# Splitting expert weights on two engines instead of three, in two halves over two token tiles

## The chip, the core and the metric

The kernel runs on one core of one Trainium2 chip. TensorE (PE in the profile) multiplies, VectorE (DVE), ScalarE (ACT) and GpSimd (POOL) work on elements, SyncE (SP) issues most of the DMAs. All engines run their own instruction streams in order and meet at semaphores. The metric is the device time of one execution in microseconds; less is better.

## What is computed

Three stages follow one another: linear attention with decay over 1536 tokens of 512 numbers, a dense two-layer network, and a network of 8 experts of which each token uses the one that a gate picks.

```python
x = attention(q, k, v, lam)                     # [1536, 512], blocks of 64 in the reference
h = np.maximum(x @ w_in, 0.0)                   # w_in [512, 2048]
x = (h * h) @ w_out                             # w_out [2048, 512]
e_idx = np.argmax(x @ w_gate, axis=1)           # 8 experts
for e in range(8):
    mask = e_idx == e
    h = np.maximum(x[mask] @ w1[e], 0.0)        # w1[e] [512, 1024]
    out[mask] = gate_w[mask, None] * eom[mask, e, None] * (h @ w2[e])   # w2[e] [1024, 512]
```

With the reference's inputs the gate gives the experts 180, 334, 245, 166, 121, 47, 176 and 267 tokens. In tiles of 128 that is 2, 3, 2, 2, 1, 1, 2 and 3, 16 tiles in all, counted here from 0. Experts are counted from 0 too: tile 9 is all that expert 4 has, and tile 10 all that expert 5 has.

## The kernel before

**Numbers in two parts.** Every matrix product is made of three products of rounded parts: a number is cast to a high part (float32r), the low part is what is left when the high part is subtracted, and high*high, high*low and low*high are added up in PSUM. So every weight has to be split before TensorE may use it: a cast (ScalarE) and then a subtraction with two inputs in SBUF. For the weights of an expert that is 8 pieces of 128x1024 numbers. Pieces 0 to 3 are `w1` (a quarter of its rows each), pieces 4 to 7 are `w2`. J is 4 and PIECES is 8 in the code.

**Stages.** The attention works through 12 units. The dense network takes three blocks of 512 tokens; in each, steps `kt` from 0 to 15 multiply up (12 matmuls into bank 0 or 1), and two steps later the product goes down (12 matmuls into banks 4 to 7). ScalarE and VectorE turn each product of an up step into the two parts of its squared relu: relu (ACT), square (DVE), cast (ACT), subtraction (DVE). A routing stage then sorts the tokens by expert with small operations, most of them on VectorE in one chain, and ends in a list of tokens for each tile. GpSimd gathers the rows of a tile from DRAM by that list (`xs`, four buffers), and later scatters the tile's result. A loop over tiles follows.

**A tile.** TensorE multiplies up the first half (12 matmuls), half of the second (6), transposes the first half of `h2`, does the other 6, transposes the next tile's `xs`, and then multiplies down: 3 matmuls, a transpose of the second half of `h2`, 21 matmuls. In between ScalarE and VectorE take relu, cast and subtract (`e_relu`, `e_hThi`, `e_hTlo`, `xsThi_ok`, `xsTlo_ok`). At the end VectorE scales the tile's result into `y2` (`e_y`), which the scatter and the next tile's first down matmul wait for.

**Splitting the experts' weights.** `raw_e` holds the unsplit pieces of one expert and `wexp` the split ones of two, in the room of the dense network's weights `win` and `wout`. SyncE loads a piece of the next expert once the piece that lay there is split. Expert 0 is split at the end of the dense network and during the routing, with all its low parts on GpSimd (`split_first`). Expert e+1 is split in the first tile of expert e: the casts on ScalarE (`split_piece`), the low parts of pieces 0, 2 and 5 on VectorE (`DVE_LO`), and those of pieces 1, 3, 4, 6 and 7 on GpSimd (`split_next`). The flag for a tile that begins an expert is read from the small table `split_i` into a register of each engine. Before the first tile of an expert TensorE waits for the low parts of pieces 0 to 3, and before its down matmuls for the rest (`elo_dve`, `elo_pool`, `elo_first`).

The names in the profile are those of the program: `wexp<-raw_e,wexp` is a low part, `wexp<-raw_e` a cast of a weight piece.

## Time and profile before

| | us |
|---|---|
| three runs: median (lowest to highest) | 588.93 (588.39 to 589.44) |
| the profiled execution: span from its first to its last instruction | 587.1 |
| median of the runs less that span (what lies around it) | 1.8 |
| attention, until the first matmuls of the dense network that don't belong to it | 0 to 73.4 |
| dense network | 73.4 to 344.6 |
| routing and the first gather, until the first expert matmul | 344.6 to 369.8 |
| 16 expert tiles | 369.8 to 579.2 |
| last scale, scatter and end | 579.2 to 587.1 |

The page of the profile gives no other time of its execution than the span, so the profiled execution's own time is taken as that span and the 1.8 us around it. All times further down are counted from the start of the span. A row of the chain names the work that ended last at each moment; a row of a timeline is one instruction, or several alike ("x4"), with the idle time of its engine before it and who ended that in square brackets.

### The profile page before, as it was taken

How to read it: one execution, taken by the hardware profiler on the slowest of the kernel's cores; microseconds unless marked ns; L12 is line 12 of the kernel's file. 1: busy time of each engine (PE TensorE's matmuls, PEld its weight loads, DVE VectorE, ACT ScalarE, POOL GpSimd, SP SyncE). 2: the span in 40 equal slices, each digit the busy share in tenths (PEclk: the TensorE clock that was granted, in tenths of full speed). 3: DMA queues.
4: the chain of work that ended last, by engine and by line, in shares of the span. 5: the costliest groups of instructions: out<-in, count | busy, mean ns of one | idle time of the engine just before them, and what ended most of it. 6: DMA issues, size and time to landing. Idle time of an engine off the chain costs nothing.

```text
span 587.1 us, 9398 instructions
## 1 busy us (share of the span) xinstructions
PE 550.1 (94%) x2971; PEld 456.5 (78%) x2972; DVE 264.3 (45%) x406; ACT 203.6 (35%) x314; POOL 172.6 (29%) x119
## 2 busy tenths in 40 slices
PE   6899999999999999999999974999999999489994
PEld 5788888888888878888887863788888888378883
DVE  3777764544332322233231258445245446954222
ACT  1122344434232222222222272626254638542120
POOL 2544000000000000000000074868448669966100
PEclk8799999999999999999999995999999999989999
DMA  8977343323010000050004054675517465561000
GB/s 165 195 153 151 96 127 107 102 78 90 20 71 1 0 2 1 1 214 0 0 0 143 0 185 130 189 268 184 198 62 276 146 226 196 202 239 54 7 36 2
DMA packets 68239, 63.33 MB, mean 108 GB/s; under 512 B 41231, under 2 KB 50447, under 8 KB 68178
## 3 DMA queue, kind: packets, MB, share of 16 engines
q1 hardware_dynamic: 65570, 55.36, 31.8%
q0 software_dynamic: 2640, 7.61, 3.8%
q8 instruction: 15, 0.25, 0.2%
q14 instruction: 14, 0.11, 0.1%
HBM read 56.40 MB, written 7.60 MB: 109 GB/s over the span
## 4 chain that ended last, share of the span: by engine, by line
PE 87%; DVE 4%; issue 3%; DMA 2%; POOL 2%; ACT 1%; DVEq 0%; SPq 0%; POOLq 0%; ACTq 0%
PE bank L995 22%; PE bank L1074 21%; PE bank L1200 14%; PE bank L1213 14%; PE bank L958 6%; DVE wexp L914 2%; PE bank L1030 2%; PE bank L1039 2%; PE bank L980 2%; PE bank L1019 2%; POOL wexp L426 1%; DMA xs<-x_rows,slot_tok 1%; DMA dmask<-decay_rows 1%; PE bank L1084 1%; DMA lam_sb<-in_lam 0%
## 5 line engine op out<-in xcount | busy, mean ns | idle before, releaser
L995 PE MATMUL bank<-x,win 128*128 (+1 forms) x576 | 139.2, 392 | 0.0
L1074 PE MATMUL bank<-wout,hsplit 128*128 128x512 f32 x576 | 137.4, 389 | 0.0
L1074 PEld LDWEIGHTS bank<-wout,hsplit 128*128 128x128 f32 x576 | 108.1, 188 | 22.5
L995 PEld LDWEIGHTS bank<-x,win 128*128 128x128 f32 x576 | 107.2, 188 | 22.5 <-issue 0.2
L1200 PE MATMUL bank<-wexp,xsT 128*128 x384 | 96.2, 400 | 9.1 <-DVE wexp L914 8.2
L426 POOL TENSOR_TENSOR wexp<-raw_e,wexp 128x1024 fp32r<-128x1024 f32 x8 | 18.9, 2388 | 282.5 <-ACT wexp L539 282.4
L443 POOL TENSOR_TENSOR wexp<-raw_e,wexp 128x1024 f32 x35 | 94.1, 2715 | 11.7 <-ACT wexp L541 10.0
L1213 PE MATMUL bank<-wexp,h2T 128*128 x384 | 95.9, 398 | 1.3 <-DVE h2T L919 1.3
L1200 PEld LDWEIGHTS bank<-wexp,xsT 128*128 128x128 f32 x384 | 72.1, 192 | 24.1 <-issue 9.7
L1213 PEld LDWEIGHTS bank<-wexp,h2T 128*128 128x128 f32 x384 | 70.0, 188 | 14.4 <-issue 1.5
L771 DVE TENSOR_TENSOR hsplit<-sq_h,hsplit 128x512 fp32r<-128x512 f32 x48 | 33.2, 692 | 83.2 <-ACT hsplit L558 83.0
L766 DVE TENSOR_TENSOR sq_h<-bank,relu_h 128x512 f32<-128x512 f32 x48 | 33.2, 691 | 79.5 <-ACT relu_h L549 79.5
L541 ACT CAST wexp<-raw_e 128x1024 f32 x56 | 56.1, 1049 | 23.0 <-PE bank L1213 19.1
L558 ACT CAST hsplit<-sq_h 128x512 fp32r<-128x512 f32 x48 | 29.8, 621 | 88.1 <-PE bank L1074 84.2
L549 ACT ACTIVATE relu_h<-bank 128x512 f32<-128x512 f32 x48 | 28.7, 598 | 83.0 <-PE bank L995 82.9
L914 DVE TENSOR_TENSOR wexp<-raw_e,wexp 128x1024 f32 x21 | 45.9, 2193 | 9.7 <-ACT wexp L541 9.7
L919 DVE TENSOR_TENSOR h2T<-bank,h2T 128x512 fp32r<-128x512 f32 x32 | 22.1, 691 | 46.0 <-ACT h2T L629 37.7
L471 POOL DMA_INDIRECT out<-y,slot_tok x16 | 16.4, 1025 | 69.7 <-DVE y L942 67.3
L942 DVE TENSOR_SCALAR y<-bank,slot_scale 128x512 f32<-128x512 f32 x16 | 12.0, 749 | 47.7 <-PE bank L1213 47.7
L625 ACT ACTIVATE h<-bank 128x512 f32<-128x512 f32 x16 | 9.6, 598 | 55.5 <-PE bank L1200 55.5
L433 POOL DMA_INDIRECT xs<-x_rows,slot_tok x17 | 18.5, 1088 | 11.4 <-DVE slot_tok L885 7.4
L405 POOL TENSOR_TENSOR kdec<-qkv,dmask 128x512 f32<-128x512 f32 x10 | 10.6, 1059 | 33.0 <-PE bank L1039 23.1
(148 smaller groups left out, 456.0 us busy)
## 6 DMA issues: line engine op xcount, KB each, us to landing
raw_e<-in_moe_w SPq DMA_DIRECT2D x64, 512.0 KB, 4.0
raw_in<-in_moe_w_in SPq DMA_DIRECT2D x16, 256.0 KB, 3.0
raw_out<-in_moe_w_out SPq DMA_DIRECT2D x16, 256.0 KB, 2.7
qkv<-in_q SPq DMA_DIRECT2D x12, 256.0 KB, 3.3
qkv<-in_k SPq DMA_DIRECT2D x12, 256.0 KB, 4.3
qkv<-in_v SPq DMA_DIRECT2D x12, 256.0 KB, 4.6
x_rows<-y_sb SPq DMA_DIRECT2D x12, 256.0 KB, 2.2
dmask<-decay_rows SPq DMA_DIRECT2D x4, 128.0 KB, 3.5
```

What stands on the lines that cost most here:

```text
L443: nc.gpsimd.tensor_tensor(buf[:, :, 1, cols], raw_e[:, i:i + 1, :], buf[:, :, 0, cols].bitcast(F32), ALU.subtract).then_inc(elo_pool, 1)
L541: nc.scalar.copy(wexp[:, bass.ds(e % 2, 1), 0, cols], raw_e[:, i:i + 1, :]).then_inc(ehi, 1)
L549: nc.scalar.activation(relu_h[:, :], bank[kt % 2][:, :], ACT.Relu).then_inc(relu_ok, 1)
L558: nc.scalar.copy(hsplit[:, kt % 2, 0, :], sq_h[:, :]).then_inc(hhi_ok, 1)
L766: nc.vector.tensor_tensor(sq_h[:, :], bank[kt % 2][:, :], relu_h[:, :], ALU.mult).then_inc(sq_ok, 1)
L771: nc.vector.tensor_tensor(hsplit[:, kt % 2, 1, :], sq_h[:, :], hsplit[:, kt % 2, 0, :].bitcast(F32), ALU.subtract).then_inc(hlo_ok, 1)
L914: nc.vector.tensor_tensor(buf[:, :, 1, cols], raw_e[:, i:i + 1, :], buf[:, :, 0, cols].bitcast(F32), ALU.subtract).then_inc(elo_dve, 1)
L958: last = nc.tensor.transpose(bank[bk][:, g * P:(g + 1) * P], src[:, g * P:(g + 1) * P], ident[:, :])
L995: last = nc.tensor.matmul(bank[kt % 2][:, :], win[:, a, j, kt * P:(kt + 1) * P], x[:, blk, c, j, :], start=(j == 0 and (a, c) == THREE[0]) ...
L1074: last = nc.tensor.matmul(bank[4 + r][:, :], hsplit[:, kt % 2, a, r * P:(r + 1) * P], wout[:, c, kt, :], start=(kt == 0 and (a, c) == THRE ...
L1200: ins = nc.tensor.matmul(bank[1 + half][:, :], xsT[:, a, j, :], wts[:, :, c, lo:lo + HALF].rearrange("p o f -> p (o f)"), start=(j == 0 an ...
L1213: ins = nc.tensor.matmul(bank[5][:, :], h2T[:, a, kt, :], wts[:, :, c, lo:lo + DM].rearrange("p o f -> p (o f)"), start=(kt == 0 and (a, c ...
```

## The change

- GpSimd splits nothing any more. It gathers, scatters, and builds the constants and the decayed keys of the attention as before.
- All low parts are made by VectorE, all casts by ScalarE.
- `win`, `wout` and `wexp` are laid out by step, so that a piece of an expert covers two steps of the dense network's weights, and can be written as soon as these two steps are done with for the last time. In the last block of the dense network, after the steps in `FIRST_AT`, all of expert 0 is split into the room of `win`, and after the steps in `SECOND_AT` pieces 0 to 3 of expert 1 into that of `wout`. Pieces 4 to 7 of expert 1 follow during the routing (casts) and before and after its last steps (low parts).
- In the tile loop there are two flags. A tile that begins an expert e (`begins`, only where e is 1 to 6) splits pieces 4 to 7 of expert e+1; a tile whose successor begins one (`ends`) splits pieces 0 to 3 of expert e+2, into the room of `w1` of the expert whose last tile it is. With the tiles of this input, tiles 2, 5, 7, 9, 10 and 11 begin and tiles 1, 4, 6, 8, 9 and 10 end.
- The relu of the second half and the scaling into `y2` go from VectorE to ScalarE, so that `e_y` now comes from ScalarE, after the casts of `ends`.
- SyncE's loads follow the new order; tables of the routing move to other room in SBUF.

```diff
-    DVE_LO = (0, 2, 5)
-    POOL_LO = tuple(i for i in range(PIECES) if i not in DVE_LO)
+    FIRST_AT = (1, 3, 5, 7, 12, 13, 14, 15)
+    SECOND_AT = (4, 6, 8, 10)
-        win = at("win", [P, 2, J, F1], F32R, win_at)
-        wout = at("wout", [P, 2, KT, DM], F32R, wout_at)
+        win = at("win", [P, KT, 2, J, P], F32R, win_at)
+        wout = at("wout", [P, KT, 2, DM], F32R, wout_at)
-        wexp = at("wexp", [P, 2, 2, PIECES * PW], F32R, win_at)
+        wexp = at("wexp", [P, 2, PIECES, 2, PW], F32R, win_at)
...
-            for i in range(PIECES):
+            def load_first(i):
                 sp.wait_ge(logit_mm, i // (PIECES // (NB - 1)) + 1)
                 load_piece(0, i)
+
+            def load_second(i):
+                sp.wait_ge(e0lo, i + 1)
+                load_piece(1, i)
+
+            for i in range(J):
+                load_first(i)
+            for i in range(J):
+                load_second(i)
+            for i in range(J, PIECES):
+                load_first(i)
+            for i in range(J, PIECES - 2):
+                load_second(i)
             for r in range(BT):
                 store_rows(NB - 1, r)
-            for i in range(PIECES):
-                sp.wait_ge(elo_first, i + 1)
-                load_piece(1, i)
+            for i in range(PIECES - 2, PIECES):
+                load_second(i)
             with sp.Fori(2, E) as e:
                 for i in range(PIECES):
...
+                    sp.wait_ge(elo, PIECES * (e - 1) + i + 1)
                     load_piece(e, i)
...
-            for i in range(PIECES - 2):
-                split_first(i)
...
             def tile(t):
-                flag = pool.value_load(split_i[0:1, t:t + 1], min_val=0, max_val=1)
-                with pool.If(flag > 0):
-                    split_next(pool.value_load(exp_i[0:1, t:t + 1], min_val=0, max_val=E - 2))
                 if t + RING < NT:
...
+            def split_second(i):
+
+                act.wait_ge(raw_e_in[i], 32)
+                if i < PIECES - 1:
+                    act.wait_ge(down_mm, (KT - 1) * (NB - 1) + 2 * i + 2)
+                else:
+                    act.wait_ge(y_mm, BT * NB)
+                nc.scalar.copy(wexp[:, 1, i, 0, :], raw_e[:, i, :]).then_inc(ehi, 1)
...
+                    if last and kt in FIRST_AT:
+                        split_first(FIRST_AT.index(kt))
+                    if last and kt in SECOND_AT:
+                        split_second(SECOND_AT.index(kt))
...
+                        with act.If(begins > 0):
+                            act.wait_ge(e_down, t + 1)
+                            split_piece(e + 1, J)
+                        act.wait_ge(e_up[0], t + 1)
+                        nc.scalar.activation(h2[:, 0:HALF], bank[1][:, :], ACT.Relu).then_inc(e_relu[0], 1)
+                        with act.If(begins > 0):
+                            split_piece(e + 1, J + 1)
...
+                        with act.If(ends > 0):
+                            for n in range(J):
+                                split_piece(e + 2, n)
+                        act.wait_ge(e_down, t + 2)
+                        if not (first and p < 2):
+                            act.wait_ge(tile_out[p % 2], 16 * (2 * i + p // 2))
+                        scale = slot_scale[:, t:t + 1] if first else slot_scale[:, bass.ds(t, 1)]
+                        nc.scalar.activation(y2[:, p % 2, :], bank[5][:, :], ACT.Copy, scale=scale).then_inc(e_y, 1)
...
-                        with dve.If(flag > 0):
-                            split_piece(e + 1, 0)
+                        with dve.If(begins > 0):
+                            split_piece(e + 1, J)
                         low_part(h2T[:, 1, 0:K2 // 2, :], heads(3), h2T[:, 0, 0:K2 // 2, :], e_hThi[0], t + 1, e_hTlo[0])
-                        dve.wait_ge(e_up[1], t + 1)
-                        nc.vector.tensor_scalar(h2[:, HALF:F2], bank[2][:, :], 0.0, None, ALU.max).then_inc(e_relu[1], 1)
+                        with dve.If(begins > 0):
+                            split_piece(e + 1, J + 1)
+                            split_piece(e + 1, J + 2)
+                        low_part(h2T[:, 1, K2 // 2:K2, :], heads(4), h2T[:, 0, K2 // 2:K2, :], e_hThi[1], t + 1, e_hTlo[1])
                         low_part(xsT[:, 1], heads(0), xsT[:, 0], xsThi_ok, t + 2, xsTlo_ok)
-                        low_part(h2T[:, 1, K2 // 2:K2, :], heads(4), h2T[:, 0, K2 // 2:K2, :], e_hThi[1], t + 1, e_hTlo[1])
...
+                        with dve.If(begins > 0):
+                            split_piece(e + 1, J + 3)
+                        with dve.If(ends > 0):
+                            for n in range(J):
+                                split_piece(e + 2, n)
+
+            for i in range(J, J + 2):
+                split_second(i)
             low_part(xsT[:, 1], heads(0), xsT[:, 0], xsThi_ok, 1, xsTlo_ok)
             dve.wait_ge(scale_mm, 1)
             nc.vector.tensor_copy(slot_scale[:, :], bank[6][:, 0:NTAB]).then_inc(scales_ok, 1)
-            dve.wait_ge(scales_ok, 1)
+            for i in range(PIECES - 2, PIECES):
+                split_second(i)
...
-                        pe.wait_ge(elo_dve, len(DVE_LO) * e + sum(n < J for n in DVE_LO))
-                        pe.wait_ge(elo_pool, len(POOL_LO) * e + sum(n < J for n in POOL_LO))
+                        pe.wait_ge(elo, PIECES * e + J)
```

How the change moves instructions is shown at two places. The first is GpSimd in its first tile. `ISA` and the loads of `split_i` and `exp_i` are register work; five low parts stood between the flag and the gather (one of them is shown):

```order
L459 TENSOR_LOAD split_i
L459 ISA x2
L460 COMPARE_AND_BRANCH
L461 TENSOR_LOAD exp_i
...
L443 TENSOR_TENSOR wexp<-raw_e,wexp 128x1024
...
L433 DMA xs<-x_rows,slot_tok 128x512
L471 DMA out<-y_75,slot_tok 1536x512
```

After the change GpSimd goes from the end of the routing into its tiles with these rows:

```order
L431 DMA xs<-x_rows,slot_tok 128x512 x4
L442 TENSOR_LOAD ends_i
L442 ISA x2
L431 DMA xs<-x_rows,slot_tok 128x512
L454 DMA out<-y_75,slot_tok 1536x512
```

The low parts, the flag and the branch are gone from GpSimd, and only the gather and the scatter of each tile are left.

The second place is ScalarE at the end of a tile and the start of the next. Before, it ended with the cast of the second half of `h2` and, in a tile with the flag, the last four casts:

```order
L633 CAST xsT<-bank 128x512
L635 CAST h2T<-bank 128x512
L636 COMPARE_AND_BRANCH
...
L541 COPY wexp<-raw_e 128x1024
...
L636 UNCONDITIONAL_BRANCH
L616 REGISTER_ALU
L616 COMPARE_AND_BRANCH
```

After the change the casts of `ends` (L638; the first of four is shown) stand before the scaling into `y_75`, and three loads of table words come before the next tile's first cast and its relu:

```order
L638 COMPARE_AND_BRANCH
...
L535 COPY wexp<-raw_e 128x1024
...
L645 ACTIVATE y_75<-bank,slot_scale 128x512
...
L612 TENSOR_LOAD split_i
L614 TENSOR_LOAD split_i
L616 TENSOR_LOAD exp_i
L618 COMPARE_AND_BRANCH
...
L535 COPY wexp<-raw_e 128x1024
L618 UNCONDITIONAL_BRANCH
L622 ACTIVATE h_77<-bank 128x512
```

The scaling has moved from VectorE to a place behind ScalarE's casts, and one more table word is read between it and the relu that TensorE waits for.

## Rows read from the trace of the kernel before

**Rows 1.** The page's head: span and number of instructions.

```profile
span 587.1 us, 9398 instructions
```

**Rows 2.** Chain of work that ended last, 479 to 545 us: start, us, what.

```profile
481.21 4.08 PE bank L1200 x18
...
503.78 11.45 DVE wexp L914
...
515.52 6.18 PE bank L1200 x18
...
529.92 4.09 PE bank L1200 x18
```

**Rows 3.** Stretches, tiles 10 and 11: busy us by engine, granted clock, DMA share, GB/s.

```profile
493.54:515.52 21.98, 12.51 (x60) 9.88 (x60) 20.65 (x9) 12.13 (x14) 21.35 (x10) 0.93 0.55 198
515.52:529.92 14.40, 14.40 (x61) 11.84 (x62) 6.54 (x8) 8.04 (x10) 9.52 (x6) 0.86 0.68 243
```

**Rows 4.** Timeline: low parts on VectorE and GpSimd, in tiles 2 and 10.

```profile
397.00 1.22 DVE L914 TENSOR_TENSOR wexp<-raw_e,wexp 128x1024 f32 x1 [1.17 <-ACT wexp L541]
...
502.46 11.68 POOL L443 TENSOR_TENSOR wexp<-raw_e,wexp 128x1024 f32 x5
...
503.78 11.44 DVE L914 TENSOR_TENSOR wexp<-raw_e,wexp 128x1024 f32 x1
```

**Rows 5.** Timeline of the routing: VectorE and GpSimd.

```profile
350.67 4.74 POOL L426 TENSOR_TENSOR wexp<-raw_e,wexp 128x1024 fp32r<-128x1024 f32 x2
...
350.80 2.40 DVE L813 TENSOR_TENSOR onehot<-logits,r_mx 128x96 f32<-128x96 f32 x1
353.24 2.28 DVE L814 TENSOR_TENSOR onehot<-onehot,desc 128x96 f32<-128x96 f32 x1
...
356.02 0.25 DVE L817 TENSOR_TENSOR onehot<-desc,r_w 128x96 f32<-128x96 f32 x1
...
362.79 1.36 POOL L433 DMA_INDIRECT xs<-x_rows,slot_tok  x1 [7.39 <-DVE slot_tok L885]
```

**Rows 6.** Groups of instructions by line, 366 to 587 us: mean ns of one.

```profile
L541 ACT CAST wexp<-raw_e 128x1024 f32 x56 | 56.1, 1049 | 23.0 <-PE bank L1213 19.1 <-issue 2.9 <-DMA raw_e<-in_moe_w 0.9
...
L942 DVE TENSOR_SCALAR y<-bank,slot_scale 128x512 f32<-128x512 f32 x16 | 12.0, 749 | 47.7 <-PE bank L1213 47.7
```

**Rows 7.** Timeline of the dense network's last block: idle gaps of ScalarE and VectorE.

```profile
290.10 0.60 ACT L549 ACTIVATE relu_h<-bank 128x512 f32<-128x512 f32 x1 [2.03 <-PE bank L995]
...
290.73 0.69 DVE L766 TENSOR_TENSOR sq_h<-bank,relu_h 128x512 f32<-128x512 f32 x1 [1.79 <-ACT relu_h L549]
```

**Rows 8.** ScalarE's sequencer from tile 9 to 10: lines L616 and L620, 489 to 498 us.

```profile
L616 ACTq MOVE  x1: 29/29/29, 489.8 to 489.8; - x1
...
L620 ACTq COMPARE_BRANCH  x1: 34/34/34, 491.2 to 491.2; - x1
```

**Rows 9.** Timeline of ScalarE: the first casts of tile 10.

```profile
493.80 2.00 ACT L541 CAST wexp<-raw_e 128x1024 f32 x2 [0.66 <-PE bank L1213]
```

**Rows 10.** Timeline of tile 1, a tile without splits of its own.

```profile
382.58 4.25 PE L1200 MATMUL bank<-wexp,xsT 128*128 x18
...
386.66 0.60 PE L958 MATMUL bank<-ident,h 128*128 128x128 f32 x4
...
388.86 0.96 PE L1213 MATMUL bank<-wexp,h2T 128*128 x3
```

**Rows 11.** Loads of expert weights: the page's DMA issues, and one stretch of 4 us.

```profile
raw_e<-in_moe_w SPq DMA_DIRECT2D x64, 512.0 KB, 4.0
...
382.00:386.00 4.00, 4.00 (x20) 3.30 (x19) 3.22 (x2) 0.87 (x2) 4.00 (x3) 1.00 0.95 365
```

**Rows 12.** Timeline: two gathers of GpSimd, the second beside VectorE's low parts.

```profile
388.55 0.96 POOL L433 DMA_INDIRECT xs<-x_rows,slot_tok  x1 [0.16 <-issue]
...
494.43 5.84 DVE L914 TENSOR_TENSOR wexp<-raw_e,wexp 128x1024 f32 x2
...
499.35 1.78 POOL L433 DMA_INDIRECT xs<-x_rows,slot_tok  x1 [0.16 <-issue]
```

More of the change, by code:

```diff
@@ L65, in at, with size @@
             return nc.alloc_sbuf_tensor_at(name, shape, dt, offset=offset)
-        def size(shape):
-            n = 4
+        def size(shape, dt=F32):
+            n = 2 if dt == BF16 else 4
             for s in shape[1:]:
@@ L79, in new @@
         def new(name, shape, dt=F32):
-            return at(name, shape, dt, region(size(shape)))
+            return at(name, shape, dt, region(size(shape, dt)))
         def carve(start, limit):
@@ L452, in _ @@
                 gather(t)
-            for i in range(PIECES - 2, PIECES):
-                split_first(i)
             pool.wait_ge(tabs_ok, 1)
@@ L778, in mlp @@
                         block_logits(blk - 1, logits[:, bass.ds(BT * (blk - 1), BT), :])
+                    if last and kt in FIRST_AT:
+                        split_first(FIRST_AT.index(kt))
+                    if last and kt in SECOND_AT:
+                        split_second(SECOND_AT.index(kt))
                 if not first:
@@ L924, in expert_tiles @@
                     with dve.If(nt > t):
[L925 removed]
+                        begins = dve.value_load(split_i[0:1, t:t + 1] if first else split_i[0:1, bass.ds(t, 1)],
+                                                min_val=0, max_val=1)
+                        ends = dve.value_load(split_i[0:1, t + 1:t + 2] if first else split_i[0:1, bass.ds(t + 1, 1)],
                                               min_val=0, max_val=1)
```

182 lines of the change are left out of this document (78 added, 104 removed).

## The prediction

> **What bounds the kernel now.** I read the page's head and slices first, then the chain that ended last, then the stretches that the chain does not give to TensorE. Nearly all of the 587.1 us [rows 1] is TensorE at its matmuls, so a change that leaves the matmuls alone, as this one does, can only win back gaps of TensorE or open new ones. There are two large gaps that GpSimd's low parts have to do with.
>
> The first is in tile 10. The chain gives a tile from its first matmul to the next tile's: tile 9 begins at 481.21, tile 10 at 493.54, so tile 9 takes 12.33 us, like the undisturbed ones. Tile 10 lasts until 515.52 and tile 11 until 529.92 [rows 2, 3]: 21.98 and 14.40 us. In tile 10 the chain leaves TensorE for one VectorE instruction of 11.45 us, a low part of a weight piece [rows 2]. The same instruction takes 1.22 us in tile 2. In tile 10 it begins while GpSimd runs five low parts back to back, 11.68 us in one stretch, and it ends 1.1 us after that stretch does [rows 4]. So it ran in the last 1.1 us, and waited before. Experts 4 and 5 have one tile each, so that splits of a whole expert follow tile by tile and GpSimd is never through in time; everywhere else it has two tiles. Tile 11 is long because TensorE's clock was down after the gap: 0.86 granted on the mean, and 18 matmuls in 6.18 us where 4.09 are usual [rows 2, 3].
>
> The second is in the routing, where a chain of VectorE operations leads to the first gather. Two of them take 2.40 and 2.28 us; one of the same form and size takes 0.25 us a little later, when GpSimd is idle. The two fill the time of two low parts of GpSimd, from 350.67 to 355.41, and the second ends 0.1 us after them [rows 5]. The gather waits for the last of that chain (7.39 us of idle time before it, ended by `slot_tok`), and the tile loop, which begins at 369.8, waits for the gather [rows 5]. The chain view names GpSimd's low parts and a nameless stretch there; the gather's own row is the better witness.
>
> **The change, part by part.**
>
> *GpSimd splits nothing.* Routing: 2.40 + 2.28 - 2 x 0.25 = **4.2 us** less, if all that follows just moves up [rows 5]. Other ends stay clear of it: ScalarE has fewer casts there than before (four instead of five after the last rows are transposed), and VectorE's low parts come after the tables.
>
> *Tile 10 and 11* return to 12.33 us: 21.98 + 14.40 - 2 x 12.33 = **11.7 us** less [rows 2, 3], the clock's share in it 2.1.
>
> *The splits move into the dense network's last block:* twelve casts of 1.05 us and twelve low parts of 1.22. Each step has a gap before ScalarE's relu (2.03 us) and before VectorE's square (1.79) in which these engines wait for TensorE or for each other [rows 4, 6, 7]; one split fits in each, and one is all that a step gets. So this costs nothing. Were the cover gone, it would be 12 x (1.05 + 1.22) = 27 us at most; TensorE asks for a square only two steps later, so that a late one has more room than the gap shows. A gain is excluded: the block can't be shorter than its matmuls, which these splits don't touch.
>
> *Relu and scaling go to ScalarE:* the relu takes the place of one on VectorE; the dense network's, of the same size, takes 0.60 on ScalarE [rows 7]. After the last tile the scaling of 0.75 on VectorE [rows 6] is on the path; at the price of that relu it is **0.15 less**.
>
> *What a tile that begins an expert now pays.* ScalarE's sequencer waits for the last down matmul, issues the scaling, then reads three table words, and only then issues the first cast, behind which the relu stands. Two such words took from 489.8 to 491.2 [rows 8], 1.4 us, hidden then behind casts; three make 2.1. They are now behind a wait that ends with the tile, so nothing hides them: before, with the words read early, the first cast came 0.26 us after tile 10's start at 493.54 [rows 2, 3, 9]. So it starts some 2.4 to 2.5 us into the tile, takes 1.05, and the relu 0.6: done at 4.15. TensorE wants it for its transposes at 386.66 - 382.58 = 4.08 us into a tile [rows 10]. That is 0.1 late, and each later step that alternates with a cast slips a little more. Bounds: nothing, if the words are read faster or earlier, and 1.05, a cast, if the relu comes behind all of it. I take 0.3, near the lower end, since in the rows the two times nearly meet. Six tiles begin an expert: **+1.8**, between 0 and 6.3.
>
> *Tiles 9 and 10 begin and end an expert:* eight casts and four or five other ScalarE steps, 8 x 1.05 + 5 x 0.6 = 11.4 us of 12.33, and on VectorE 8 x 1.22 + 3 x 0.69 = 11.8 [rows 4, 6, 7]. Both fit, with no slack for a wait. The next tile's first low part waits behind four others. Bounds 0 and, say, one cast and one low part each, 2.3: I take 0.5 for each of the two: **+1.0**, between 0 and 4.6.
>
> *Loads.* A new expert in every tile asks for 8 x 0.52 MB in 12.33 us, 340 GB/s; one stretch of the trace moved 365 [rows 11]. Loads are asked for when the piece of the expert before is split, most of a tile ahead of 4.0 us to landing, so I put nothing down.
>
> *GpSimd's gathers and scatters beside VectorE's many low parts.* A gather takes 0.96 us alone; one that began 0.92 us before VectorE's low parts ended took 1.78 [rows 12], so it was held up by what was left of them. By this row each gather or scatter may wait up to a low part, and a low part perhaps for a gather. Gathers are four tiles ahead and scatters one, so this is hidden; were a low part held by 1 us in tiles 10 and 11, it would be inside the bounds just given. The Trainium skill (SBUF — State Buffer, Who interferes with whom) infers that a two-input VectorE instruction does not keep GpSimd from writing descriptors, because it takes only the read side that they share; by that, the gather's 0.8 us would be something else and nothing would ever be held up here. The row speaks against it, at least for these gathers, which read their index from SBUF; the sum is the same by both, only the upper bound falls by 2 us with the rule.
>
> **Sum:** -4.2 - 11.7 - 0.15 + 1.8 + 1.0 = -13.25. The profiled execution spans 587.1 us, so 573.85 after. The median of the runs is 588.93, 1.8 over that span: **575.7 us**.
>
> **Rivals.**
>
> 1. *VectorE and ScalarE become the bound wherever an expert begins.* For it: the sums of 11.4 and 11.8 of 12.33 us, in order and tied to each other, and the words behind a wait. Against it: only two tiles are that full. At 1.05 for each of six tiles and 2.3 for each of two, +10.9 instead of +2.8: 583.8; halfway, 579.7. Chance 0.2, with all from 577.5 up to 584.
> 2. *VectorE's waits go on,* held by gathers, scatters or by something that only looks like GpSimd's low parts. For it: two GpSimd instructions a tile remain. Against it: the ends coincide to 0.1 us in the routing. If the gap of tiles 10 and 11 stayed by half, 5.9 us come back: 581.6. Chance 0.05.
> 3. *All is won and the words cost nothing.* For it: in the rows the relu is only 0.1 us late, and a few tenths earlier it would be in time. Against it: the words do stand behind the wait. The sum without its two plus terms: 572.9. Chance 0.15, with all from 571 to 573.5.
> 4. *Slower.* The scaling into `y2` now stands behind four casts that wait for their loads, and TensorE's first down matmul of the next tile waits for it. For it: nothing else stands between them, so a late load is paid in full. TensorE asks 388.86 - 382.58 = 6.28 us into the tile. The casts begin when these first down matmuls (0.96), the transposes (0.60), their cast (0.6) and one cast of a piece (1.05) are done, 9.5 us into a tile of 12.33, and take 4.2, so they end 1.4 us into the next, the scaling at 2.0 [rows 6, 7, 10]: 4.3 us of slack. To eat the gain of 16.05, loads would have to come 4.3 + 16.05 / 6 = 7.0 us late at each of the six changes. Against it: with 4.0 us to landing and loads a tile ahead this is far off. At 8 us late each time it ends at 572.9 + 6 x 3.7 = 595.1. Chance 0.03.
>
> **How the numbers follow.** The forecast, 573.5 to 577.5, has 0.57; with the others that makes 1. The range runs from 571, where everything is won and a little more, to 582, which takes in rival 1 past its middle and rival 2; it leaves out about one case in ten. A measurement of this kernel tells 0.2% (1.2 us) from no change, and only rival 4 or an accident like it comes near that: faster 0.95, same 0.02, slower 0.03.
>
> **What would show it.** Routing: no operation of 96 numbers over 0.5 us, and the first expert matmul near 365.6 instead of 369.8. Tiles: sixteen of 12.3 to 12.7 us, the ones that begin an expert the longer ones; no low part over about 2.3 us. ScalarE: the first cast of such a tile some 2.5 us into it. Last block of the dense network: as long as before. The forecast is wrong if tile 10 or 11 still shows a gap of several us, if tiles 2, 5 and 7 lose over 1 us each, or if the routing's gain is given back before the first tile.

## The result and the profile after

The changed kernel takes **574.03 us** (median of 4 runs, 571.83 to 575.58) beside 589.18 (4 runs, 588.39 to 590.43): a ratio of 0.9743, 95% interval 0.9717 to 0.9769, or 15.2 us less. The forecast was 575.7.

The profiled execution took 571.83. This is the page's span. Line numbers in rows are from here on those of the kernel that the row is from.

```profile
span 570.1 us, 9273 instructions
```

The span is 17.0 us shorter than in [rows 1]. Both spans are cut here at the same events: the end of the dense network's last matmul, the first expert matmul, the end of the last one.

| stretch | before, us | after, us | difference | forecast |
|---|---|---|---|---|
| to the end of the dense network | 344.74 | 342.39 | -2.35 | 0 |
| routing | 25.09 | 20.73 | -4.36 | -4.2 |
| sixteen tiles | 209.34 | 199.02 | -10.32 | -8.9 (-11.7 + 1.8 + 1.0) |
| tail | 7.90 | 7.97 | +0.07 | -0.15 |

The first line is not the change's (below); without it 14.6 us are won, where 13.25 were forecast.

The chain of work that ended last (start, us, what) shows the end of the dense network and then tiles, each from its first 18 matmuls to the next such row: here tiles 0, 2, 5, 6, 10, 11, 12 and 13 begin, in this order.

```profile
339.89 2.50 PE bank L1099 x11
...
363.12 4.38 PE bank L1225 x18
...
388.07 4.09 PE bank L1225 x18
392.16 0.44 PE bank L983 x4
...
425.01 4.08 PE bank L1225 x18
429.10 0.66 PE bank L983 x4
...
431.58 0.83 PE bank L1238 x3
...
437.64 4.08 PE bank L1225 x18
441.72 0.44 PE bank L983 x4
...
487.58 4.08 PE bank L1225 x18
...
500.22 4.08 PE bank L1225 x18
...
512.84 4.08 PE bank L1225 x18
...
525.18 4.09 PE bank L1225 x18
```

Tile 10 takes 12.64 us and tile 11 12.62, where [rows 3] had 21.98 and 14.40; the 11.45 us of VectorE and the slow 18 matmuls of [rows 2] are gone. Tile 5, which begins an expert, takes 12.63 us, and tile 12, which doesn't, 12.34. The 0.3 us can be read in the chain: TensorE's four transposes of tile 5 take 0.66 us of the chain instead of the 0.44 of tile 6, and a little later three down matmuls take 0.83 instead of some 0.73. The first and larger part is TensorE waiting for ScalarE's relu, as its weight loads for these transposes (PEld) say in the timeline:

```profile
429.10 0.42 PEld L983 LDWEIGHTS bank<-ident,h 128*128 128x128 f32 x4 [0.43 <-ACT h L622]
```

Tiles 7 and 9 are alike (12.68 and 12.61 from first matmul to first matmul). Tile 2 begins an expert too, but has the 0.44 of an undisturbed tile.

The timeline of VectorE and of GpSimd in the routing answers to [rows 5]: the two operations on `onehot` take 0.25 and 0.26 us instead of 2.40 and 2.28, and the first gather starts 13.9 us behind the end of the dense network instead of 18.05.

```profile
348.46 0.25 DVE L839 TENSOR_TENSOR onehot<-logits,r_mx 128x96 f32<-128x96 f32 x1
348.75 0.26 DVE L840 TENSOR_TENSOR onehot<-onehot,desc 128x96 f32<-128x96 f32 x1
...
356.29 1.36 POOL L431 DMA_INDIRECT xs<-x_rows,slot_tok  x1 [299.85 <-DVE slot_tok L911]
```

The timeline of ScalarE shows why a tile that begins an expert is 0.3 us longer, and why tile 2 isn't. First tile 2 (begins at 388.07), then tile 5 (at 425.01):

```profile
388.11 0.69 ACT L645 ACTIVATE y<-bank,slot_scale 128x512 f32<-128x512 f32 x1 [0.42 <-PE bank L1238]
390.07 1.05 ACT L535 CAST wexp<-raw_e 128x1024 f32 x1 [1.27 <-issue]
391.02 0.59 ACT L622 ACTIVATE h<-bank 128x512 f32<-128x512 f32 x1
...
425.22 0.69 ACT L645 ACTIVATE y<-bank,slot_scale 128x512 f32<-128x512 f32 x1 [0.59 <-PE bank L1238]
427.50 1.05 ACT L535 CAST wexp<-raw_e 128x1024 f32 x1 [1.59 <-issue]
428.46 0.59 ACT L622 ACTIVATE h<-bank 128x512 f32<-128x512 f32 x1
```

Between the scaling into `y2` (L645) and the first cast, ScalarE runs nothing for 1.27 and 1.59 us, and no engine or transfer is named as releaser, only "issue": these are the table words. In tile 5 the cast starts 2.49 us into the tile (worked out: 2.4 to 2.5) and the relu is done 4.04 us into it. The transposes that read it begin 3.92 us into an undisturbed tile by their own row (in tile 6 at 441.56, the tile at 437.64), so the relu is 0.12 us late; the chain's row for them says 441.72 because it counts them only from the end of the matmuls before, which they overlap. In tile 2 cast and relu come 0.5 us earlier, and that is enough: the first four tiles are written out with fixed table addresses, the others compute them from the loop's index.

The stretch views of the dense network's last block and of tiles 10 and 11 (busy us of PE, PEld, DVE, ACT, POOL, then the granted clock, DMA share, GB/s):

```profile
305.00:342.40 37.40, 37.40 (x168) 29.95 (x167) 15.33 (x19) 13.36 (x20) 0.00 (x0) 1.00 0.24 89
...
487.58:500.22 12.64, 12.61 (x61) 10.16 (x61) 11.16 (x12) 10.80 (x15) 3.66 (x2) 1.00 0.98 352
500.22:512.84 12.62, 12.60 (x62) 10.16 (x61) 9.47 (x10) 7.59 (x11) 3.66 (x2) 1.00 0.26 89
```

TensorE is busy all of the 37.40 us while the splits run beside it. Tile 10, the full one, has VectorE at 11.16 and ScalarE at 10.80 of 12.64 us, and is no longer than tile 11 with less to do.

**The 2.35 us that are not the change's.** They come from the first 45 us, in the attention, whose instructions the change does not touch. The stretch of 5 to 45 us, first in the kernel before, then in the changed one:

```profile
5.00:45.00 40.00, 35.67 (x336) 31.09 (x336) 25.76 (x48) 7.03 (x12) 14.58 (x16) 0.87 0.96 180
```

```profile
5.00:45.00 40.00, 36.95 (x360) 32.21 (x360) 27.27 (x51) 7.62 (x13) 15.39 (x17) 1.00 0.97 186
```

In this execution of the changed kernel TensorE's clock was never lowered there (1.00, 2.4 GHz throughout), in that of the kernel before it was 0.87 on the mean. What counts is the clock from 16 to 22 us, where the attention's first units run: 0.58 on the mean before, 1.00 after. In a second profile of the same changed kernel (experiment e8) it was 0.72 there and the dense network ended at 343.75; in e12, which has the same attention, 0.67 and 344.45. So nearly all of the 2.35 us belongs to the execution and not to the kernel.

### The profile page after: what moved, and what is told of

Same layout as the page of the kernel before. It is cut to its first block, busy times and chain, and to the rows that moved or that the text cites. A ratio compares the mean times of both kernels' runs of the same rounds, so it can differ in the third digit from the quotient of the medians.

```text
span 570.1 us, 9273 instructions
## 1 busy us (share of the span) xinstructions
PE 548.1 (96%) x2971; PEld 454.2 (80%) x2972; DVE 265.6 (47%) x417; ACT 220.7 (39%) x346; POOL 62.0 (11%) x76
## 4 chain that ended last, share of the span: by engine, by line
PE 92%; DVE 3%; DMA 2%; issue 1%; ACT 1%; SPq 0%; POOL 0%; DVEq 0%; ACTq 0%; POOLq 0%
PE bank L1020 23%; PE bank L1099 23%; PE bank L1238 16%; PE bank L1225 15%; PE bank L983 6%; PE bank L1055 2%; PE bank L1005 2%; PE bank L1064 2%; PE bank L1044 2%; PE bank L1109 1%; DMA dmask<-decay_rows 1%; DMA lam_sb<-in_lam 1%; DMA decay_rows<-zrow 0%; DVE wexp L777 0%; DVE zrow L673 0%
## 5 line engine op out<-in xcount | busy, mean ns | idle before, releaser
L1225 PE MATMUL bank<-wexp,xsT 128*128 x384 | 94.2, 394 | 0.8 <-DVE xsT L942 0.8
L1225 PEld LDWEIGHTS bank<-wexp,xsT 128*128 128x128 f32 x384 | 70.8, 188 | 15.0 <-issue 1.0
L937 DVE TENSOR_TENSOR wexp<-raw_e,wexp 128x1024 f32 x48 | 56.4, 1221 | 10.2 <-ACT wexp L535 9.8
L535 ACT CAST wexp<-raw_e 128x1024 f32 x48 | 48.4, 1049 | 8.8 <-issue 8.7
L454 POOL DMA_INDIRECT out<-y,slot_tok x16 | 18.1, 1130 | 166.3 <-ACT y L645 166.3
L645 ACT ACTIVATE y<-bank,slot_scale 128x512 f32<-128x512 f32 x16 | 11.0, 689 | 41.7 <-PE bank L1238 41.7
L983 PEld LDWEIGHTS bank<-ident,h 128*128 128x128 f32 x128 | 15.6, 140 | 5.8 <-ACT h L622 2.2
L983 PE MATMUL bank<-ident,h 128*128 128x128 f32 x128 | 19.5, 274 | 0.1
L702 DVE TENSOR_TENSOR sc<-bank,dmask 128x512 f32<-128x512 f32 x24 | 15.5, 686 | 6.9 <-DMA dmask<-decay_rows 5.9
L492 ACT COPY kT<-bank 128x512 f32<-128x512 f32 x11 | 6.4, 586 | 31.3 <-PE bank L983 31.3
```

Source lines behind the costliest of these rows:

```text
L535: nc.scalar.copy(wexp[:, bass.ds(e % 2, 1), i, 0, :], raw_e[:, i:i + 1, :]).then_inc(ehi, 1)
L937: nc.vector.tensor_tensor(buf[:, :, 1, :], raw_e[:, i:i + 1, :], buf[:, :, 0, :].bitcast(F32), ALU.subtract).then_inc(elo, 1)
L983: last = nc.tensor.transpose(bank[bk][:, g * P:(g + 1) * P], src[:, g * P:(g + 1) * P], ident[:, :])
L1225: ins = nc.tensor.matmul(bank[1 + half][:, :], xsT[:, a, j, :], wts[:, :, j, c, lo:lo + HALF].rearrange("p o f -> p (o f)"), start=(j == 0 ...
```

## The experiments

Theory 1 is that of the prediction: a two-input VectorE instruction waits while GpSimd makes low parts, and the gain is the end of these waits. Theory 2, the rival, gives the gain to the new order: halves over two tiles, and the first expert inside the dense network. Where an effect of many us was asked for, one run stands beside one of the kernel before; where less counted, four or five runs stand beside nine.

**e1: GpSimd reads again.** The changed kernel, with two subtractions of constants on GpSimd behind each scatter. `link` waits for each before the next.

```diff
+        pool_pad = new("pool_pad", [P, 8, P])
...
+                wide = ident[:, :].unsqueeze(1).broadcast_to([P, 8, P])
+                for n in range(2):
+                    link(nc.gpsimd.tensor_tensor(pool_pad[:, :, :], wide, wide, ALU.subtract))
```

> The changed kernel, and in each tile after its scatter GpSimd makes two subtractions of 128x1024 numbers from constants in SBUF into a spare buffer that nobody reads, some 2.4 us each. Theory 1 (VectorE's two-input low parts and GpSimd instructions that read SBUF keep each other waiting, and that made both gaps): low parts that run at the same time take up to 2.4 us longer each, and the six tiles that begin an expert get 1 to 3 us longer, 6 to 18 us in all; tiles without low parts stay at 12.3 us. Theory 2 (the gaps came from the amount: a whole expert in one tile, on a slow GpSimd; the two engines do not hold each other): GpSimd is on nobody's path, low parts stay at 1.2 us and all tiles at 12.3 to 12.6 us.

Measured: 580.73 us (one run; 587.52 for the kernel before on the same chip). The tiles' sum is 205.1, 6.1 over the changed kernel's, and all of it lies in the six tiles that begin an expert, 13.5 to 13.7 us each, the lower end of what theory 1 expected; tiles without splits stay at 12.3. The timeline of GpSimd and VectorE in tile 5:

```profile
429.02 4.77 POOL L448 TENSOR_TENSOR pool_pad<-ident 128x1024 f32<-128x1024 f32 x2
...
430.14 1.90 DVE L944 TENSOR_TENSOR wexp<-raw_e,wexp 128x1024 f32 x1 [2.16 <-ACT wexp L542]
...
432.57 3.44 DVE L944 TENSOR_TENSOR wexp<-raw_e,wexp 128x1024 f32 x2
```

A low part that begins inside GpSimd's stretch takes 1.90 us instead of 1.22, the next two 3.44 instead of 2.35, and GpSimd's two subtractions, 3.90 us in the tile before, 4.77. So subtractions on GpSimd bring VectorE's waits back although the order is the new one. Theory 1 stands, theory 2 doesn't explain it.

**e2: GpSimd writes only.** The same with five fills of the spare room instead.

```diff
+                for n in range(5):
+                    link(nc.gpsimd.memset(pool_pad[:, :, :], 0.0))
```

> The same place and about the same time on GpSimd, but five fills of 128x1024 numbers (0.95 us each in the kernel before) instead of two subtractions: they write SBUF and read nothing. Theory 1 with the rule of the Trainium skill (SBUF — State Buffer, Who interferes with whom), by which a two-input VectorE instruction meets only a GpSimd instruction that reads SBUF: low parts 1.2 us, tiles as in the changed kernel, 12.3 to 12.6 us. A wider theory 1 (any GpSimd work holds VectorE): as with the subtractions, 6 to 18 us. Theory 2: nothing.

Measured: 575.25 us (one run, 587.52 before), tiles' sum 199.04, as in the changed kernel. The same place in tile 5:

```profile
427.44 5.04 POOL L447 MEMSET pool_pad<- 128x1024 f32 x5
...
428.61 1.23 DVE L943 TENSOR_TENSOR wexp<-raw_e,wexp 128x1024 f32 x1 [2.15 <-ACT wexp L541]
```

The low part lies inside 5.04 us of GpSimd's work and takes its 1.23. It is reading on GpSimd's side that holds VectorE, not work there as such. The Trainium skill (SBUF — State Buffer, Who interferes with whom) says just this, that a VectorE instruction with two SBUF inputs contends with a GpSimd instruction that reads SBUF and not with one that only writes it; both runs agree, 1.90 and 1.23 us.

**e11 and e12: with and without a break.** In e1 VectorE got its turn between two subtractions; in [rows 4] it waited through five low parts. The two kernels run the same four subtractions behind each scatter; e11 waits once at their end, e12 behind each.

```diff
+                wide = ident[:, :].unsqueeze(1).broadcast_to([P, 5, P])
+                for n in range(4):
+                    nc.gpsimd.tensor_tensor(pool_pad[:, n, :, :], wide, wide, ALU.subtract).then_inc(pool_step, 1)
+                steps[0] += 4
+                pool.wait_ge(pool_step, steps[0])
```

```diff
+                for n in range(4):
+                    link(nc.gpsimd.tensor_tensor(pool_pad[:, n, :, :], wide, wide, ALU.subtract))
```

> The changed kernel with four GpSimd subtractions of 128x640 (constants into spare room) after the scatter of every tile, back to back: one wait at the end of the four. At the price of the 128x1024 ones in the run with two, 1.93 us, each is about 1.2 us alone, four 4.8. Theory A (VectorE waits until a run of GpSimd's two-input instructions that stand ready one behind the other has ended, as in tile 10 of the kernel before): in tiles 2, 5, 7, 9, 10, 11 the first low part, which starts about 1 us into the run, takes 4 to 5 us instead of 1.22, these tiles grow by 2 to 4 us each over the changed kernel's 12.6, and GpSimd's four stay at 4.8. Theory B (VectorE waits for the one that is running, and then has its turn): low parts up to 2.4 us, GpSimd's four stretched to 6 or more, tiles + 1 to 2 us, no different from the run with a wait behind each. Tiles without splits 12.3 by both.

> The same four subtractions, each waited for before the next one is issued. Both theories: VectorE gets in between two of them, low parts of up to 2.4 us and none longer, GpSimd's four stretched, the tiles that begin an expert + 1 to 2 us over the changed kernel's 12.6. If low parts of 4 us show here too, it is the number of subtractions and not the missing break between them.

Measured: 605.92 us without the breaks, 582.80 with them (one run each, 590.37 for the kernel before). Tile 5 in the timeline, first e11, then e12:

```profile
433.91 4.91 POOL L448 TENSOR_TENSOR pool_pad<-ident 128x640 bf16<-128x640 f32 x4
...
435.02 4.89 DVE L946 TENSOR_TENSOR wexp<-raw_e,wexp 128x1024 f32 x1 [2.13 <-ACT wexp L544]
...
440.76 1.64 PE L1247 MATMUL bank<-wexp,h2T 128*128 x3 [3.04 <-DVE h2T L951]
```

```profile
431.11 7.88 POOL L448 TENSOR_TENSOR pool_pad<-ident 128x640 bf16<-128x640 f32 x4
...
432.22 1.27 DVE L944 TENSOR_TENSOR wexp<-raw_e,wexp 128x1024 f32 x1 [2.14 <-ACT wexp L542]
```

Without a break GpSimd's four take 4.91 us, as if it were alone, and VectorE's low part, which starts 1.11 us into them, ends 1.09 us after them: it ran only then. With a break behind each, the low part takes 1.27, and it is GpSimd that is stretched, to 7.88 (5.28 in tile 6, where no low part runs beside them). The tiles that begin an expert take 15.8 to 19.5 us in e11 and 13.25 to 13.5 in e12, there a little less than the 13.6 to 14.6 expected. The low parts are as expected of theory A in e11, the tiles longer than the expected 14.6 to 16.6, since the clock fell behind the gap (0.90 in tile 5), which the expectation had left out.

**e3: is there room in the dense network?** The splits in its last block are made twice, the second into spare room.

```diff
+            def pad_cast(i):
+                act.wait_ge(pad_lo, pads[0])
+                pads[0] += 1
+                nc.scalar.copy(pad[:, :], raw_e[:, i, :]).then_inc(pad_hi, 1)
...
+            def pad_sub(i):
+                pads[0] += 1
+                dve.wait_ge(pad_hi, pads[0])
+                nc.vector.tensor_tensor(pad[:, :], raw_e[:, i, :], pad[:, :], ALU.subtract).then_inc(pad_lo, 1)
```

> The changed kernel with the splits in the last block of the dense network doubled: beside each of the twelve casts a second one of the same piece into a spare buffer, and beside each low part a second subtraction there. If the twelve splits are covered with room to spare, as predicted, the block stays as long as before to 0.3 us, even with two of each to a gap of 2.03 us on ScalarE and 1.79 on VectorE. If the cover is just enough or already used up, twelve steps lose up to 1.05 + 1.22 us each, up to 27 us; a loss of 2 us or more would say that the prediction's zero had no room.

Measured: 573.50 us (one run, 587.52 before). From its first to its last matmul the dense network takes 271.55 us, the changed kernel's 271.50 and that of the kernel before 271.56. The end of its last block:

```profile
305.00:343.80 38.80, 38.80 (x175) 31.11 (x174) 20.70 (x24) 18.59 (x25) 0.00 (x0) 1.00 0.24 86
```

VectorE has 20.70 us of work in these 38.80 and ScalarE 18.59, where the changed kernel has 15.33 and 13.36 in 37.40, and TensorE still has no gap. Twelve splits cost nothing, and twenty-four don't either.

**e4: only the routing's waits.** The kernel before, with two of the six early low parts of expert 0 moved behind the four gathers on GpSimd.

```diff
-            for i in range(PIECES - 2):
+            for i in range(J):
                 split_first(i)
...
-            for i in range(PIECES - 2, PIECES):
+            for i in range(J, PIECES):
                 split_first(i)
```

> The kernel before with one thing moved: GpSimd makes the low parts of pieces 4 and 5 of expert 0 after the first four gathers, with those of 6 and 7, and so is idle while VectorE makes the one-hot table of the routing. Theory 1: the two operations of 2.40 and 2.28 us take 0.25 each, and the first gather starts 4.2 us earlier after the end of the dense network; tile 0 then waits some 1 us for the late low parts, so that about 3 us are left at the end. Theory 2: the two operations stay long, or others in the chain take their time, and the gather starts when it did.

Measured: 593.78 us (one run, 587.52 before): slower. The routing did what theory 1 says: the two operations took 0.25 and 0.26 us, and it took 20.5 us instead of 25.09. But tile 0 took 23.2. The timeline of tile 0:

```profile
362.79 9.40 POOL L426 TENSOR_TENSOR wexp<-raw_e,wexp 128x1024 fp32r<-128x1024 f32 x4
...
367.46 10.40 DVE L914 TENSOR_TENSOR wexp<-raw_e,wexp 128x1024 f32 x1 [3.51 <-ACT wexp L541]
...
372.16 4.62 POOL L443 TENSOR_TENSOR wexp<-raw_e,wexp 128x1024 f32 x2
...
378.72 1.64 PE L1213 MATMUL bank<-wexp,h2T 128*128 x3 [7.60 <-DVE h2T L919]
```

GpSimd runs six low parts back to back until 376.78, and VectorE's low part, begun at 367.46 with four of the six still to run, ends 1.08 us after that. The expected gain forgot what the prediction says of tile 10: the moved low parts make the same wait where they are put. The 10.40 us were not foreseen; they are theory 1 at a third place.

**e5: only the loop's low parts.** The kernel before with all low parts of the loop on VectorE, a whole expert in one tile as before; the order and the routing are untouched.

```diff
-    DVE_LO = (0, 2, 5)
+    DVE_LO = tuple(range(PIECES))
...
-                flag = pool.value_load(split_i[0:1, t:t + 1], min_val=0, max_val=1)
-                with pool.If(flag > 0):
-                    split_next(pool.value_load(exp_i[0:1, t:t + 1], min_val=0, max_val=E - 2))
...
```

> The kernel before, and in the tile loop alone VectorE makes all eight low parts of an expert, still in the expert before's first tile; GpSimd only gathers and scatters there, but makes expert 0's low parts as before. Theory 1: with GpSimd quiet each low part takes 1.22 us, tile 10 falls from 21.98 to 12.3 to 13.5 us (8 x 1.22 + 4 x 0.69 = 12.5 us of VectorE work in a tile of 12.33) and tile 11 to about as much; 10 to 11.7 us gained in all, ratio about 0.981. Theory 2 (two halves over two tiles are what counts): a whole expert in one tile is still too much, tile 10 keeps a gap of 3 us or more, the gain is below 8 us.

Measured: 577.73 us (4 runs, 576.35 to 578.54) beside 588.32 (9 runs), ratio 0.9805, 0.9777 to 0.9832. The routing keeps its 25.4 us, and the tiles' sum falls to 198.96, beside 199.02 in the changed kernel. So inside the loop nearly all comes from GpSimd's silence: tiles 10 and 11 take 12.72 and 12.59 us with all eight splits of an expert in one tile, as the chain shows (tile 12 begins at 518.96).

```profile
493.65 4.09 PE bank L1200 x18
...
506.37 4.09 PE bank L1200 x18
```

That the sums are equal hides two small things. Here no tile waits for table words, while the changed kernel loses 0.3 us in each of five tiles to them; and tile 0, at a clock of 0.93, takes 13.33 us here and 12.45 there. Where the words are out of the way too (e6, e7), tiles 10 and 11 take 12.3 us each with the halves, so the halves over two tiles bring some 0.3 us in each of these two.

**e9: all low parts on VectorE, old places.** The kernel before without GpSimd's low parts; those of expert 0 come after the routing's tables.

```diff
...
+            for i in range(2):
+                split_first(i)
             low_part(xsT[:, 1], heads(0), xsT[:, 0], xsThi_ok, 1, xsTlo_ok)
+            for i in range(2, J):
+                split_first(i)
             dve.wait_ge(scale_mm, 1)
             nc.vector.tensor_copy(slot_scale[:, :], bank[6][:, 0:NTAB]).then_inc(scales_ok, 1)
+            for i in range(J, PIECES):
+                split_first(i)
...
```

> The kernel before with one part of the change alone: every low part on VectorE, GpSimd only gathers and scatters, but in the old order and layout: expert 0 is cast at the end of the dense network and during the routing, its eight low parts stand on VectorE behind the routing's tables and around the first xs, and expert e+1 is split in the first tile of expert e. Theory 1 says that a quiet GpSimd is nearly the whole gain: routing 4.2 us shorter, tiles 10 and 11 as in the run that took GpSimd out of the loop (12.7 and 12.6 us), less 0.5 to 2 us in tile 0 that waits for low parts; ratio 0.973 to 0.978. If the halves and the early room count on their own, this stays 4 us or more behind the changed kernel: over 0.98.

Measured: 576.28 us (5 runs, 576.04 to 578.25) beside 587.79 (9 runs), ratio 0.9824, 0.9797 to 0.9852. That is outside the 0.973 to 0.978 of theory 1 and above the 0.98 that was named for the case that the halves and the early room count on their own. The routing takes 24.3 us: the gather is early, but the first expert matmul now waits for the low parts, as the timeline of TensorE and VectorE shows.

```profile
363.08 2.35 DVE L927 TENSOR_TENSOR wexp<-raw_e,wexp 128x1024 fp32r<-128x1024 f32 x2
...
367.00 3.24 PE L1189 MATMUL bank<-wexp,xsT 128*128 x7 [4.67 <-DVE wexp L927]
```

So GpSimd's silence alone is not enough in the routing; the low parts of expert 0 must be done elsewhere. That is what their place in the dense network is worth: 24.3 against 20.9 us of routing in e8, 3.4 us. Tile 0 loses 1.4 us more (13.84 at a clock of 0.89, 12.42 at 1.00 in e8); whether that belongs to the place is open, since tile 0 had the same 0.89 in e10 without such a wait. Tiles 5, 7, 9, 10 and 11 are together 1.1 us shorter here, without the table words. The medians differ by 3.1 us, 576.28 to 573.15, on two chips; by the ratios it is more, 0.9824 to 0.9729.

**e6: the words before the wait.** The changed kernel; in three tiles of four (all but 3, 7, 11 and so on) ScalarE reads the words of the next tile before it waits for the last down matmul. Tiles 4, 8 and 12, which still read their own, don't begin an expert here.

```diff
+                        if p < RING - 1:
+                            ahead = word(split_i, t + 2, 1), word(exp_i, t + 1, E - 1)
                         act.wait_ge(e_down, t + 2)
```

> The changed kernel, but ScalarE reads the next tile's table words before it waits for the last down matmul, in three of four tiles, those that begin an expert among them. If the reads behind that wait are what delays the first cast and with it the relu that TensorE needs, as predicted: the first cast comes some 0.5 us into such a tile instead of 2.0 to 2.5, tiles 5, 7, 9, 10 and 11 take 12.3 us instead of 12.6, and 1.5 us are gained over the changed kernel. If it is the casts themselves: no change of these tiles.

Measured: 571.89 us (5 runs, 571.30 to 573.61) beside 588.32 (9 runs), ratio 0.9714, 0.9690 to 0.9738. ScalarE in tile 5 (begins at 426.57):

```profile
426.78 0.69 ACT L648 ACTIVATE y<-bank,slot_scale 128x512 f32<-128x512 f32 x1 [0.59 <-PE bank L1245]
427.37 1.04 ACT L535 CAST wexp<-raw_e 128x1024 f32 x1
429.33 0.60 ACT L623 ACTIVATE h<-bank 128x512 f32<-128x512 f32 x1 [0.92 <-PE bank L1232]
```

The cast follows the scaling with no gap, and the relu now waits for TensorE instead of the other way. All tiles but the first and last take 12.31 to 12.34 us, their sum is 197.43, 1.6 less than in the changed kernel. The words are the whole cost of the beginning tiles.

**e7 and e10: the scaling back on VectorE.** Twice the same kernel; VectorE waits for the last down matmul and scales into `y2`, so that ScalarE reads its words while TensorE still works.

```diff
-                        nc.scalar.activation(y2[:, p % 2, :], bank[5][:, :], ACT.Copy, scale=scale).then_inc(e_y, 1)
...
+                        nc.vector.tensor_scalar(y2[:, p % 2, :], bank[5][:, :], scale, None, ALU.mult).then_inc(e_y, 1)
```

> The changed kernel with the scaling into y2 back on VectorE, at the end of its tile, behind its low parts. If the words behind ScalarE's wait cost the 0.3 us: tiles 5 and 7 fall to 12.3 us, since ScalarE no longer waits for the last down matmul before it reads. VectorE then has 11.8 + 0.75 us in tiles 9 and 10, so that tiles 10 and 11 may lose up to 0.5 us. Within 1 us of the changed kernel in all. If VectorE's waits or GpSimd's remaining instructions hold it, several us lost in tiles 10 and 11.

> The changed kernel with the scaling back on VectorE, which was the fastest so far in three rounds (0.9688), in five rounds: 0.969, with all tiles but the first and the last at 12.3 to 12.4 us. If its lead came from the clock in the attention and not from the tiles, the ratio is 0.971 or more.

Measured: 570.96 us (4 runs, 570.02 to 571.96) beside 588.32 (9 runs), ratio 0.9688, 0.9663 to 0.9714; the second time 571.71 (5 runs, 571.60 to 573.50) beside 587.79 (9 runs), ratio 0.9733, 0.9710 to 0.9757. Tiles 2, 5, 7, 9, 10 and 11 take 12.29 to 12.35 us in both, so the 0.3 us each are won back, and tiles 10 and 11 lose nothing, where up to 0.5 us was expected. The second ratio is not the 0.969 expected but above the 0.971 that was named for a lead which doesn't come from the tiles: the tiles came out the same again, the rest of the first run's lead did not. In the second profile tile 0 took 13.95 us at a clock of 0.89; the clock was down (0.50) in the 4 us before it.

**e8: the changed kernel again,** as the yardstick of e5 to e7.

> The changed kernel again, beside the others on the same chip, as their yardstick: 0.974 of the kernel before, with begin tiles 5, 7, 9, 10 and 11 at 12.6 us and the others at 12.3.

Measured: 573.15 us (5 runs, 572.20 to 573.46) beside 588.32 (9 runs), ratio 0.9729, 0.9708 to 0.9751. Routing 20.88 us, tiles 5, 7, 9, 10 and 11 between 12.62 and 12.67. By the tiles e6 and e7 are 1.5 us better than the changed kernel; by the medians 1.3 to 2.2, and by the ratios the second run of e7's kernel (0.9733) can't be told from e8 (0.9729). So that they beat the changed kernel is likely, from the tiles and three medians, but its size isn't settled.

## Why the prediction was right, step by step

*GpSimd splits nothing, routing: -4.2 predicted, -4.36 measured.* The two operations fell to 0.25 and 0.26 us, as priced, and all behind them moved up. e4 and e9 show the two halves of it: without GpSimd's low parts the gather is early in both, and e9 adds that the place in the dense network is needed so that VectorE's low parts don't take the time back. The prediction had that condition in half a sentence ("VectorE's low parts come after the tables"), without a price; it is 3.4 us of routing (e9).

*Tiles 10 and 11: -11.7 predicted.* The gap of 9.65 us and the clock's 2.07 went. e5 wins it by itself, and e11 makes such a gap anew. What was read from one row (begun inside GpSimd's stretch, ended 1.1 us after it) holds in [rows 4], e4 and e11: 1.08 or 1.09 us after the stretch each time.

*Splits in the dense network: nothing.* Right (271.50 us against 271.56 before), and e3 doubles them without a cost.

*Words behind the wait: +1.8 for six tiles.* The mechanism is right: the first cast 2.49 us into the tile, 0.3 us lost, shown by e6. That the tenths are right too is partly luck. A word takes 0.6 us and not 0.7, but the first is read only some 0.4 us into the tile and not 0.26, and 0.3 us lie between the last and the cast. And the sum counted ScalarE's times from the tile's start in the chain but the 4.08 us from the start of the tile's first row, 0.16 us earlier (382.58 and 382.74 for tile 1), so that the relu it put 0.1 us late was some 0.2 late by its own rows. The loss holds in five tiles, 1.5 us; tile 2 was counted though its words are read from fixed addresses and come 0.5 us sooner.

*Full tiles 9 and 10: +1.0.* They lost nothing beyond the 0.3 of the words: 12.61 and 12.64 us. VectorE's 11.16 and ScalarE's 10.80 of 12.64 us (worked out: 11.8 and 11.4) do fit, and the price of a lost low part was too careful. This is the term that was mis-sized most. With tile 2, and with 0.3 us that tile 0 took less than before (12.45 for 12.74), it comes to 1.6 us, where 1.4 lie between forecast and measured in the tiles.

*Tail: -0.15.* It was +0.07. The scaling takes 0.69 us on ScalarE and not the 0.60 of the relu, as the chain's last rows show, and the gain of 0.06 against [rows 6] didn't come through to the end. Up to the start of the last scatter 0.10 us are won (it starts 1.70 us behind the last matmul, 1.80 before); the loss lies behind that start, where the scatter and its landing take 6.27 us instead of 6.10, and why is open.

```profile
562.36 0.70 ACT y L645
...
563.85 0.98 POOL out L454
```

*Gathers and scatters: hidden, with a bound.* A gather in tile 10 begins 0.17 us into a low part and takes 1.91 us, and one in tile 11 the same; away from low parts the loop's gathers take 0.97 or 0.98. So GpSimd is held by VectorE's low parts as [rows 12] said, against what the Trainium skill infers for descriptors (SBUF — State Buffer, Who interferes with whom), and it is hidden as predicted. In the changed kernel, the timeline of both engines:

```profile
491.46 1.22 DVE L937 TENSOR_TENSOR wexp<-raw_e,wexp 128x1024 f32 x1 [1.03 <-ACT wexp L535]
```

```profile
491.63 1.91 POOL L431 DMA_INDIRECT xs<-x_rows,slot_tok  x1 [0.30 <-issue]
```

No low part was held by a gather: all 64 on VectorE took at most 1.23 us.

*The rivals.* Rival 1 (VectorE and ScalarE become the bound) has its place, the beginning tiles, but not its price: 0.3 us each instead of 1.05 and 2.3. Rival 2 (VectorE's waits go on) is out by the 1.23 us. Rival 3 (all won) is not the changed kernel, but it is what e6 is: with the words out of the way the tiles have no loss left. Rival 4 (late loads) had nothing to show: the full tile moved 352 GB/s and TensorE didn't wait.

The span came out 3.7 us under the 573.85 worked out, 2.35 of that in the attention, nearly all through the clock there, and the median 1.7 us under the forecast.

## What to carry to other kernels

An instruction that takes ten times its usual time beside another engine's busy stretch, and ends a fixed time after that stretch, has waited for all of it: price it by its usual duration, and look for every other place where the same pair of engines meets, the place to which the work is moved included. Before work is taken from an engine, find where its taker is idle on both sides of the critical stretch; here the low parts were free in the dense network and cost 3.4 us in the routing (e9). Reads of table words by a sequencer are work like any other: put them ahead of the wait that ends last.

## What the runs showed of the hardware that was not expected

- A run of GpSimd's two-input instructions that stand ready one behind the other keeps a two-input VectorE instruction out until its end: 4.89 us where it met a run of four (e11), 10.40 where four of six were still to run (e4), 11.44 where it met a run of five [rows 4], with 1.22 usual. A wait behind each of GpSimd's instructions turns it round: 1.27 for the low part, and GpSimd's four, with their waits, take 7.88 us instead of 5.28 (e12). The same work differs by 23 us over the kernel (one run each).
- Fills on GpSimd, 5.04 us of them around a low part, hold VectorE not at all (e2: 1.23 us).
- A table word costs ScalarE's sequencer 0.6 us, when its address is computed from the loop's index. The chain of e11, where it runs through them in tile 5, gives the first instruction of each of the three words, and of what comes behind them (the prediction had 0.7 each from [rows 8]):

```profile
431.52 0.04 ACTq L621
...
432.12 0.05 ACTq L623
...
432.73 0.04 ACTq L625
...
433.33 0.03 ACTq L627
```

- The clock under the attention's first units, 16 to 22 us, differs from one execution to the next of kernels that are alike there: 0.58, 0.67, 0.72 and 1.00 on the mean in four profiles, with the dense network ending at 344.74, 344.45, 343.75 and 342.39. The mean over the first 45 us hides it: e8 and e2 have 0.96 alike and end 1.7 us apart (e2 at 342.04, with 1.00 from 16 to 22 us).
